# Group ranks in a later visit and in float32r, the second static block's subtraction ahead of the plan, drains moved

## What was changed

Ranks of the groups 0 to 5 are made eight steps into the next group's MLP instead of four, in that group's third visit and not its second; VectorE picks the experts one step later (three steps in), and takes the ranks eight steps in. Group 6 keeps its steps (two and four). The two rank products, until now float32, read float32r copies (`counters`, `pick_r`, `cum_r`). Behind the last step VectorE makes the first gather's row numbers itself (GpSimd did), then subtracts the second static block's turned hidden values (`turned_hidden_a(1)`), and only then goes on to the plan. TensorE reads the plan after the first product of the first planned block and not before. GpSimd's drain for a block's rows stands behind the picking of numbers and ahead of the wait for the result.

```diff
@@ -77,7 +77,9 @@
 POOLED = 6
-RANKED_BEFORE = {CPG * (G + 2) + 2: G for G in range(GROUPS - 2)}
+RANKED_BEFORE = {CPG * (G + 3): G for G in range(GROUPS - 3)}
+ROUTE_AT = {FT * (G + 1) + (3 if G < LATE - 1 else 2): G for G in range(LATE)}
+RANK_AT = {FT * (G + 1) + (8 if G < LATE - 1 else 4): G for G in range(LATE)}
@@ -118,8 +120,10 @@
         lg = sb("lg", [P, CPG, GATES])
-        pick = sb("pick", [P, CPG, E])
-        cum = sb("cum", [P, 2 * CPG + 1, E])
+        pick_r = sb("pick", [P, CPG, E], F32R)
+        cum_r = sb("cum", [P, 2 * CPG + 1, E], F32R)
+        pick, cum = pick_r[:].bitcast(F32), cum_r[:].bitcast(F32)
+        counters = sb("counters", [P, 2, P], F32R)
         slot = sb("slot", [P, CPG, E])
@@ -897,12 +901,12 @@
                 else:
-                    y_bank_free(min(CPG * (G + 2) + 1, CHUNKS))
+                    y_bank_free(min(CPG * (G + 2) + 2, CHUNKS))
                 if G > 0:
                     pe.wait_ge(s_slot, G)
-                pe.matmul(ranks_in(G)[:, 0:(CPG + 1) * E], ones,
-                          cum[:, CPG * (G % 2):CPG * (G % 2) + CPG + 1, :].rearrange("a i e -> a (i e)"), start=True, stop=False)
-                pe.matmul(ranks_in(G)[:, 0:CPG * E], before, pick[:].rearrange("a i e -> a (i e)"),
+                pe.matmul(ranks_in(G)[:, 0:(CPG + 1) * E], counters[:, 0, :],
+                          cum_r[:, CPG * (G % 2):CPG * (G % 2) + CPG + 1, :].rearrange("a i e -> a (i e)"), start=True, stop=False)
+                pe.matmul(ranks_in(G)[:, 0:CPG * E], counters[:, 1, :], pick_r[:].rearrange("a i e -> a (i e)"),
                           start=False, stop=True).then_inc(s_ranked, 1)
@@ -1031,8 +1035,8 @@
             for step in range(STEPS):
-                if step > FT and step % FT == 4:
-                    rank(step // FT - 1)
+                if step in RANK_AT:
+                    rank(RANK_AT[step])
                 n = ENDS_AT.get(step)
@@ -1064,9 +1068,6 @@
             second_product_a(1, range(0, 4))
-            pe.wait_ge(s_plan_done, 1)
-            blocks = pe.value_load(plan[0:1, TOTAL:TOTAL + 1], min_val=E, max_val=BLOCKS)
-            load_entries(pe, regs, 0)
             second_product_a(1, range(4, 6))
@@ -1074,6 +1075,9 @@
             first_product(0, 0, True)
+            pe.wait_ge(s_plan_done, 1)
+            blocks = pe.value_load(plan[0:1, TOTAL:TOTAL + 1], min_val=E, max_val=BLOCKS)
+            load_entries(pe, regs, 0)
             pe.wait_ge(rows_in[1], 16)
@@ -1369,8 +1373,8 @@
                     high_gates((step + 1) // 4)
-                if step > FT and step % FT == 3:
-                    exponents(step // FT - 1)
+                if step - 1 in ROUTE_AT:
+                    exponents(ROUTE_AT[step - 1])
                 if STEPS - 10 <= step < STEPS - 4:
@@ -1696,12 +1700,12 @@
                 linked(dve.scalar_tensor_tensor(rmax[:], skip, 0.0, rmax[:], ALU.is_le, ALU.add))
-                linked(dve.tensor_tensor(pick[:], rev[:], spread(rmax[:], 2, ie), ALU.is_equal))
+                linked(dve.tensor_tensor(pick_r[:], rev[:], spread(rmax[:], 2, ie), ALU.is_equal))
                 for i in range(CPG):
...
                     if n == 2 * CPG - 1:
-                        dve.tensor_tensor(cum[:, 0, :], cum[:, n, :], pick[:, i, :], ALU.add)
-                    ins = dve.tensor_tensor(cum[:, n + 1, :], cum[:, n, :], pick[:, i, :], ALU.add)
+                        dve.tensor_tensor(cum_r[:, 0, :], cum[:, n, :], pick[:, i, :], ALU.add)
+                    ins = dve.tensor_tensor(cum_r[:, n + 1, :], cum[:, n, :], pick[:, i, :], ALU.add)
                     if i < CPG - 1:
@@ -1710,7 +1714,7 @@
                 if G < LATE:
-                    dve.wait_ge(s_y_front, min(CPG * (G + 2) + 2, CHUNKS) - JOINED)
+                    dve.wait_ge(s_y_front, min(CPG * (G + 2) + 3, CHUNKS) - JOINED)
                 so_far = ranks_in(G)[:, CPG * E:(CPG + 1) * E]
@@ -1752,7 +1756,7 @@
                 dve.wait_ge(s_slot, G + 1)
-                linked(dve.tensor_tensor(slot[:], slot[:], pick[:], ALU.mult))
+                linked(dve.tensor_tensor(slot[:], slot[:], pick, ALU.mult))
                 linked(dve.tensor_reduce(spot[:], slot[:], AX.X, ALU.add))
@@ -1764,6 +1768,8 @@
                 dve.wait_ge(s_const2_in, 16)
+                dve.tensor_copy(counters[:, 0, :], ones)
+                dve.tensor_copy(counters[:, 1, :], before)
                 dve.memset(cum[:, 0, :], 0.0)
@@ -1833,9 +1839,9 @@
                     leaky(step + 2)
-                if step > FT and step % FT == 5:
-                    route_gates(step // FT - 1)
-                    route_spots(step // FT - 1)
+                if step - 1 in RANK_AT:
+                    route_gates(RANK_AT[step - 1])
+                    route_spots(RANK_AT[step - 1])
                 n = MASK_AT.get(step)
@@ -1877,11 +1883,11 @@
                     low_gates((step + 1) // 4)
-                if step > FT and step % FT == 2:
-                    route_a(step // FT - 1)
-                if step > FT and step % FT == 4:
-                    take_ranks(step // FT - 1)
-                if step == FT * (CHOSEN + 1) + 4:
+                if step in ROUTE_AT:
+                    route_a(ROUTE_AT[step])
+                if step in RANK_AT:
+                    take_ranks(RANK_AT[step])
+                if RANK_AT.get(step) == CHOSEN:
                     choose()
@@ -1917,6 +1923,9 @@
             low_w2_early(0, (2,))
+            first = dve.alloc_register("dve_first_spot")
+            dve.load(first, first_spot[0:1, 0:1])
+            spot_0 = dve.snap(first, min_val=0, max_val=SPOTS - 1)
             je = [P, COLS, E]
@@ -1927,6 +1936,9 @@
             dve.wait_ge(s_found, 16)
+            dve.tensor_scalar(get[0][:], found[:, bass.ds(spot_0, 1), 0], float(NO_ROW), float(TOKENS - 1), ALU.add,
+                              ALU.min).then_inc(s_ids_get, 1)
+            turned_hidden_a(1)
             dve.tensor_scalar(id_get[:], found[:, :, 0], float(NO_ROW), float(TOKENS - 1), ALU.add,
@@ -1942,7 +1954,6 @@
-            turned_hidden_a(1)
             dve.tensor_scalar(id_put[:], found[:, :, 0], float(NO_ROW), None, ALU.add).then_inc(s_spots, 1)
@@ -2114,12 +2125,9 @@
             reg = pool.alloc_register("pool_spot")
-            pool.load(reg, first_spot[0:1, 0:1])
-            spot_0 = pool.snap(reg, min_val=0, max_val=SPOTS - 1)
             pool.wait_ge(s_z_store, 16 * 2 * TILES)
+            gather(0, 0)
             pool.wait_ge(s_spots, 1)
-            pick_ids(0, spot_0)
-            gather(0, 0)
             pool.wait_ge(s_plan_done, 1)
@@ -2132,7 +2140,6 @@
                 pool.sem_inc(s_res_free, 1)
-                pool.drain()
                 pool.tensor_copy(put[u % 2][:], id_put[:, bass.ds(spot_at(reg, j), 1)]).then_inc(s_ids_put, 1)
@@ -2140,6 +2147,7 @@
                     pick_ids(u, spot_at(far, j + UNROLL))
+                pool.drain()
                 pool.wait_ge(s_res_done, j + 1)
...
                 pool.indirect_dma_start(
```

## What the kernel has to compute

```python
def _attn_ref(r, k, v, w, u):                 # 4 x 8 x 768 x 48
    for t in range(S):
        cur = np.einsum('bhd,bhe->bhde', u[None] * kt, vt)
        y[:, :, t] = np.einsum('bhd,bhde->bhe', rt, state + cur)
        state = w[None, :, :, None] * state + np.einsum('bhd,bhe->bhde', kt, vt)
def _moe_ref(x, w_in, w_out):                 # 384 -> 2048 -> 384
    h = x @ w_in
    g = np.maximum(0.01 * h, h)
    return g @ w_out
def _moe2_ref(x, w_skip, w_gate, w1, w2):     # 8 experts, 384 -> 1024 -> 384
    do_compute = x @ w_skip > 0
    out = x.copy()
    xc = x[do_compute]
    logits = xc @ w_gate
    e_idx = np.argmax(logits, axis=1)
    ...
    for e in range(E):
        mask = e_idx == e
        h = np.maximum(xc[mask] @ w1[e], 0.0)
        y[mask] = gate_w[mask, None] * (h @ w2[e])
    out[do_compute] = xc + y
```

## Baseline

| | |
|---|---|
| median of 3 runs | 657.8 us (657.75 to 657.94) |
| the profiled execution | 658.11 us, its span 656.3 us |
| granted TensorE clock | 0.997 |
| TensorE matmuls | 643.6 us busy, 98% of the span |
| TensorE weight loads | 609.9 us, 93% |
| VectorE | 399.3 us, 61% |
| ScalarE | 316.3 us, 48% |
| GpSimd | 87.3 us, 13% |
| share of the chain that ended last | TensorE 88%, VectorE 5%, issue 2%, DMA 2% |

### One profiled run, no edit

The page is one execution under the profiler, slowest core; times in us unless marked ns, Lnnn a source line. Parts: engine busy times, 40 slices in busy tenths (PEclk is TensorE's granted clock), DMA queues, the critical chain, the costliest instruction groups (busy, mean ns, idle before and its releaser), DMA issues.

```text
span 656.3 us, 14301 instructions
## 1 busy us (share of the span) xinstructions
PE 643.6 (98%) x4733; PEld 609.9 (93%) x4734; DVE 399.3 (61%) x868; ACT 316.3 (48%) x702; POOL 87.3 (13%) x102
## 2 busy tenths in 40 slices
PE   7999999999999999999999999999999999999997
PEld 7889999999999999999999999999999988999996
DVE  7786766644666466646556544653367674784763
ACT  5475534444344534354435444443335545854752
POOL 5140000100020002000200100010012152233311
PEclk9999999999999999999999999999999999999999
DMA  8956644211421142222224130200703437881710
GB/s 216 286 157 211 216 118 157 73 50 56 138 73 49 36 135 74 61 80 85 73 66 125 38 82 5 93 13 14 264 2 122 169 106 290 290 334 55 278 50 18
DMA packets 39325, 78.09 MB, mean 119 GB/s; under 512 B 9032, under 2 KB 27494, under 8 KB 39216
## 3 DMA queue, kind: packets, MB, share of 16 engines
q1 hardware_dynamic: 34272, 62.96, 30.6%
q10 hardware_dynamic: 2432, 9.76, 4.4%
q0 software_dynamic: 2560, 4.58, 2.2%
HBM read 61.68 MB, written 13.00 MB: 114 GB/s over the span
## 4 chain that ended last, share of the span: by engine, by line
PE 88%; DVE 5%; issue 2%; DMA 2%; ACT 1%; POOL 1%; SPq 0%; POOLq 0%; ACTq 0%; DVEq 0%
PE bank L867 30%; PE bank L890 28%; PE bank L980 8%; PE bank L1000 7%; PE bank L712 4%; PE bank L784 3%; PE bank L791 2%; PE bank L805 1%; PE bank L991 1%; DMA stage<-in_rk_t 1%; DVE g_lo L1559 1%; PE bank L948 1%; PE bank L755 1%; DVE x_lo L1546 1%; PE bank L969 0%
## 5 line engine op out<-in xcount | busy, mean ns | idle before, releaser
L1552 DVE TENSOR_TENSOR h_sb<-h_sb,bank 128x384 f32<-128x384 f32 x128 | 70.6, 552 | 160.1 <-ACT h_sb L1226 160.0
L1226 ACT ACTIVATE h_sb<-bank 128x384 f32<-128x384 f32 x128 | 62.9, 492 | 151.2 <-PE bank L867 151.1
L867 PE MATMUL bank<-x_hi,win_hi 128*128 128x384 f32 x384 | 132.6, 345 | 1.1 <-DVE win_lo L1598 0.7
L890 PE MATMUL bank<-wout_hi,g_hi 128*128 128x394 f32 x384 | 131.7, 343 | 0.4 <-issue 0.4
L890 PE MATMUL bank<-wout_hi,g_lo 128*128 128x394 f32 x384 | 131.2, 342 | 0.0
L890 PE MATMUL bank<-wout_lo,g_hi 128*128 128x394 f32 x384 | 131.1, 341 | 0.0
L867 PE MATMUL bank<-x_hi,win_lo 128*128 128x384 f32 x384 | 129.4, 337 | 0.0
L867 PE MATMUL bank<-x_lo,win_hi 128*128 128x384 f32 x384 | 129.2, 336 | 0.0
L1233 ACT ACTIVATE g_hi<-h_sb 128x384 fp32r<-128x384 f32 x128 | 66.8, 522 | 72.8 <-DVE h_sb L1552 72.8
L1559 DVE TENSOR_TENSOR g_lo<-h_sb,g_hi 128x384 fp32r<-128x384 f32 x128 | 71.8, 561 | 26.7 <-ACT g_hi L1233 25.7
L2054 POOL DMA_INDIRECT id_list<-idgate,dst x24 | 26.3, 1094 | 444.4 <-DVE dst L1761 439.5
(11 more groups left out here) (260 smaller groups left out, 908.6 us busy)
## 6 DMA issues: line engine op xcount, KB each, us to landing
raw<-in_experts SPq DMA_DIRECT2D x32, 768.0 KB, 5.9
rkt<-in_rk_t SPq DMA_DIRECT2D x46, 192.0 KB, 3.7
rkn<-in_rk_nat SPq DMA_DIRECT2D x21, 384.0 KB, 3.1
v<-in_v_nat SPq DMA_DIRECT2D x24, 192.0 KB, 2.8
z_rows<-z_sb SPq DMA_DIRECT2D x24, 192.0 KB, 2.9
out<-z_sb SPq DMA_DIRECT2D x24, 192.0 KB, 2.9
stage<-in_win ACTq DMA_DIRECT2D x4, 768.0 KB, 4.4
stage<-in_wout_t ACTq DMA_DIRECT2D x4, 768.0 KB, 7.5
```

What stands on the lines that cost most here:

```text
L867: mm = pe.matmul(h_ps[t % 2][:, 0:GT], a[:, kk, cols], b[G % 2][:, kk, :], start=n == 0, stop=n == 3 * KT - 1)
L890: mm = pe.matmul(z_ps[i][:, 0:ZW], a[t % 3][:, tok], b[:, f, :], start=f == 0 and j == 0, stop=f == FT - 1 and j == 2)
L1226: act.activation(h_sb[t % 2][:], h_ps[t % 2][:, 0:GT], ACT.Copy, scale=SLOPE).then_inc(s_h_scaled, 1)
L1552: dve.tensor_tensor(h_sb[t % 2][:], h_sb[t % 2][:], h_ps[t % 2][:, 0:GT], ALU.max).then_inc(s_leaky, 1)
```

## A guess before measuring

TensorE was taken to bound the kernel, its matmuls busy for 98% of the span. Terms: 2.7 + 1.2 + 0.9 - 0.5 - 0.3 = 4.0 us less, 653.8 us, range 652.0 to 656.0.

## Measured

Faster: a run takes 0.92% less time than it did.

The changed kernel takes 652.34 us (median; 651.55 to 653.11), the kernel before, run beside it, 657.87 us. The ratio is 0.9908, with a 95% interval of 0.9889 to 0.9928: 5.5 us less by the medians, 6.0 by the ratio (4.7 to 7.3, its interval). The forecast was 4.0 us less.

A forecast was written before the change was run, and what follows sets the result against it.

The forecast's parts named there:

- the ranks' terms: TensorE's ranks between MLP matmuls and a visit: 2.7 us from waits removed and 1.2 us from float32r passes.
- VectorE's work beside a visit: VectorE's routing (choice of experts) moved beside a visit: charged as a loss of 0.3 us.
- The part behind the last step: Behind the last MLP step: 0.9 us gained at the second static block, less 0.5 us for reading the plan later.
- The wait before a rank: TensorE's six waits for VectorE's counts go with more steps between choice and rank: about 0.45 us each, 2.7 us.
- Passes: Rank products in float32r need two passes instead of four: 0.15 us for each of eight ranks, 1.2 us.
- strongest way to the other side: Choice of experts delays VectorE's MLP halves 1 us in six groups, later plan costs 2 us: 660 us; slower 0.06.
- The second static block: Its product's 1.0 us wait for VectorE goes when the subtraction stands ahead of the plan: 0.9 us gained.
- the later reading: TensorE reads the plan behind the first planned block's first product: charged 0.5 us more than is saved.
- The moved drain: GpSimd's drain, moved behind the picking of numbers: worth nothing.

## Looking back

### Why the prediction was wrong in size and right in its main mechanism

The forecast was 4.0 us less, 653.8 us with a range of 652.0 to 656.0. Measured are 5.5 us less by the medians and 6.0 by the ratio, 652.3 us beside 657.9: faster, as forecast, but more so than the range allows when the ratio is laid on the 657.8 us from which it started (651.8 us). The interval of the ratio (4.7 to 7.3 us less) reaches into the range; that the forecast was too small is shown by the traces more than by the time.

**The step that failed: the size of the ranks' terms.** The forecast took 2.7 us for the waits before the ranks and 1.2 us for their passes, less 0.3 us for VectorE's work beside a visit: 3.6 us. The runs showed 3.2 us, 1.8 us and no loss: 5.0 us. The part behind the last step, forecast as 0.4 us gained, brought next to nothing; this second miss went the other way and hid some of the first.

**Main cause of the measured time: the ranks.** With the later visit and float32r alone the kernel took 652.3 us, a ratio of 0.9925 (0.9897 to 0.9954), as fast as the whole change. Between the first and the last MLP step TensorE needs 486.5 us before and 481.8 after. That is 4.7 us for seven of the eight ranks (4.8 when the first steps, which vary by some tenths between traces, are left out); the eighth, behind the last step, takes 0.2 us less.

**The wait before a rank: right, too small.** Taken were 0.45 us for each of six groups, 2.7 us. With the places alone changed it was 0.53 each, 3.2 us. The profile had the number: TensorE's weight loads waited 3.4 us for VectorE's counts, 0.57 us each. The forecast looked at one group as well, in which the rank started 0.37 us late, and settled between the two without a reason for the middle.

**Passes: right, too small.** Taken were 0.15 us per rank, 1.2 us in all, of 0.28 us that two passes seemed to cost. With float32r alone it was 0.23 us per rank, 1.8 us for eight. The last group's rank, which nothing holds up, shows it: 0.36 us before, 0.14 after. Half of 0.36 is 0.18, so more than half went, and nothing had to be kept back for the change of operands. The Trainium skill (FP8 and Floating Point Precision, section on TensorE's precision) has four passes for a true float32 product. The records here show two matmuls and two weight loads for one float32 product and one of each for float32r.

**VectorE's work beside a visit: wrong sign.** A loss of 0.3 us was charged. With the choice of experts put back to the step before, TensorE lost 0.5 us in one group, 0.3 of it listed as a wait for VectorE; with the choice beside the visit the table of waits of the changed kernel has no wait for VectorE in those groups. That is one trace of the kernel with the choice put back. The 660 us of the forecast's strongest way to the other side do not come out of its terms: 1 us in each of six groups and 2 us for the plan on 657.8 are 665.8 us before anything is saved.

**The second static block: the wait went, the time stayed.** 0.9 us gained less 0.5 us for the later reading was the forecast. TensorE did start the planned blocks 1.3 us earlier. But the plan came later against it, with it the second gather of rows, and with that the first load of the expert weights for the loop over the planned blocks (22.7 us behind the last MLP step instead of 21.4). Before the eighth block TensorE waited 1.4 us for ScalarE, which waited for weights. With this part of the change alone, drains included, the kernel took 658.05 us, a ratio of 1.0002 (0.9978 to 1.0026), and its trace was 0.5 us longer behind the last MLP step. What the forecast had wrong here was that it followed the later plan no further than to TensorE's own reading of it. The wait before the eighth block was not of one size: 0.5 to 1.7 us in three other traces with the new order and the moved drain, and absent with the plan first again, with weights issued earlier, and with the drain put back. What besides the later stream sets it stays open.

**The moved drain: "nothing" was wrong.** With GpSimd's drain put back alone, the changed kernel took 655.35 us, a ratio of 0.9943, beside 652.99 us and 0.9913 on the same chip for the changed kernel with only the choice of experts one step earlier: 2.4 us more. The drain lasted until an earlier gather had landed, up to 5.4 us, everything GpSimd did for the next blocks stood behind it, and TensorE waited 1.7 us for rows. The trace, of the fastest execution, accounts for 1.1 us of the 2.4. Moved alone in the kernel before, the drain changed nothing that could be measured (0.9995, 0.9976 to 1.0014): there TensorE is later by 1.3 us at the start of the blocks, and in its profiled execution no rows were late. So the forecast's "nothing" holds, as far as could be measured, for the drain alone, and fails for it beside the new order on VectorE.

**What is left.** The traces give 4.7 us for seven ranks. For all that stands behind the last MLP step, the eighth rank's 0.2 us included, they give 0.1 us between the two kernels and 0.5 between the two with only the expert number masked once more: 4.8 to 5.2 in all, less 0.1 us behind the last matmul. The interval of the measured difference, 4.7 to 7.3 us, includes that. Where the granted clock was 0.998 or more, 46 executions of the kernel before have a median of 657.4 us, and seven of the changed kernel, with and without the masking, 652.15: 5.3 us. So a rest of some tenths of a microsecond may be real and is not pinned down. The 1.9 us by which the profiled executions differ in their start is no part of it: starts in which the clock did not fall again reached the first MLP matmul between 21.6 and 23.1 us, in kernels of either kind, and the one with 3.4 us at the lower clock at 23.5 us. That some executions of the kernel before have a late gather, as the changed kernel had with its drain put back, would explain some of it: nine of the 46 took over 659 us, and none of the seven over 653.2. No trace shows such an execution.

### What to carry to other kernels

When a busy engine needs a result from another one, ask for it some steps later in the order of the work; here four more steps removed the whole of a wait that was read from the table of waits, and the table's total (3.4 us, of which 3.2 came back), not one instance in the timeline, was near the right size. When an order is turned around, follow the one that comes later to everything that hangs on it, loads of other queues included: a wait at the start of a loop that is held by a stream of loads comes back at the wait for the stream. A drain that lasts until a gather in flight has landed, as it did here in 57 of 57 cases, belongs behind the work that does not need it. Two parts that are each worth nothing can still depend on each other: here the ranks' change alone was as fast as the whole, and the new order at its end cost 2.4 us where the drain was left in its old place.

### What was not expected

- The lower level of TensorE's clock was granted a second time in the start of some executions (3.4 us of it in the profiled execution before, 6.8 us in the one with the places alone) while the engine was busy; the first MLP matmul started at 23.5 and 24.9 us, and at 21.6 to 23.1 us in the others.
- A drain on GpSimd lasted as long as the gather issued before it was under way: 5.44 us from 599.65, until 0.13 us after the landing of a gather that took 6.7 us. Drains of 4.75 to 5.3 us stand in four of the kernels with the old order and the old place of the drain as well, and there no rows came late.
- Issuing weights earlier by 5.4 us took a wait away and made another, since the second gather then came 0.8 us late; with half of them issued early there was neither.
